# The opening of a delta-rule scan with two feed-forward blocks, rebuilt: second tile's Gram products to ScalarE, separate tiles for the second solve and the second q, another order of the first two steps

## The edit

Seven edits, all in the opening and the first feed-forward tile: ScalarE evicts and scales `kk` of the second tile during the first solve; the second solve gets tiles of its own (`sol_b1`, `sol_f1`, whose unit matrix ScalarE writes), and so does q of the second step (`qa1`); SyncE's queue is put in another order; y of the first step is produced with products of 64x64 after the state update, and `k_s(1)` no longer waits for it; y of the second step starts with the last heads; and the low halves of all weight pieces of the first block are computed on VectorE, in gaps of the opening and in the first tile.

```diff
-FIRST_PLAN = Plan(1, 8, 11, 13, 16, 19, 21, 24, 25, 26, 28)
+FIRST_PLAN = Plan(1, 10, 13, 15, 18, 21, 23, 26, 27, 28, 29)
...
-    START_HI = 3
-    POOL_LOW = 2
+    HIGH_AT = {0: 2, 1: 3, 2: 4, 3: 5, 8: 6, 9: 7}
...
@ SyncE: the queue after load_blocks(0)
-            load_v(0)
-            sp.wait_ge(s.qa_zero, 1)
             load_q(0)
-            load_swapped(0)
             load_k_first(2)
             load_k_first(3)
             store_beside(0, s.o0_stored)
             store_beside(1, s.o0_stored)
+            load_q(1)
+            load_v(0)
+            load_swapped(0)
             sp.wait_ge(s.nz_zero, 1)
             load_kn(0)
+            load_k(1)
             load_piece(0)
-            load_piece(1)
-            load_k(1)
+            sp.wait_ge(s.cg_ready, 3)
+            store_blocks(2, BLOCKS, s.b_stored)
+            sp.wait_ge(s.cg_ready, 4)
+            store_blocks(3, BLOCKS, s.b_stored)
+            store_beside(2, s.o_stored)
+            store_beside(3, s.o_stored)
             load_ob(0)
             load_ob(1)
+            load_blocks(1)
+            load_piece(1)
+            sp.dma_start(rows_of[2][:], kn[2]).then_inc(s.rows_in2, 16)
+            load_swapped(1)
             sp.wait_ge(s.fz_zero, 2)
-            sp.wait_ge(s.cg_ready, 3)
-            store_blocks(2, BLOCKS, s.b_stored)
             load_f1(0)
+            load_f1(1)
             load_fz(0, [1])
-            load_f1(1)
             load_fz(1)
-            sp.wait_ge(s.cg_ready, 4)
-            store_blocks(3, BLOCKS, s.b_stored)
-            load_blocks(1)
-            store_beside(2, s.o_stored)
-            store_beside(3, s.o_stored)
             load_v(1)
             load_piece(2)
...
-            load_q(1)
             load_kn(1)
-            load_swapped(1)
...
@ GpSimd
-            for i in range(POOL_LOW):
-                split_low(i)
-            for g in range(1, CYCLES):
+            pool.wait_ge(s.unit1_ready, 2)
+            pool.wait_ge(s.solb1_in, 16)
+            substitute(pool, nc.gpsimd, s.sol_link, 0, sol_b1, sol_f1, (d.sol_tmp[:],), one, s.solved)
+            for g in range(2, CYCLES):
                 solve(g)
...
@ TensorE
             def k_s(c):
...
-                pe.wait_ge(s.y_ready, 2 * c)
+                if c > 1:
+                    pe.wait_ge(s.y_ready, 2 * c)
...
+            def first_y():
+                pe.wait_ge(s.cg_ready, 4)
+                pe.wait_ge(s.w_ready, 2)
+                pe.wait_ge(s.a_ready, 2)
+                for j in range(ROWS):
+                    for r, h in TILES:
+                        at = slot(h, j)
+                        last = nc.tensor.matmul(first_y_out(r, j, h), sw_of(r, at)[half(1 - r)], d.qa[half(1 - r), r, at, :], start=True, stop=True)
+                last.then_inc(s.y_done, 1)
+
+            def second_y():
+                pe.wait_ge(s.y_ready, 2)
+                pe.wait_ge(s.w_ready, 4)
+                for at in (3, 2, 0, 1):
+                    for u in range(at, PAIRS, BP):
+                        for h in range(2):
+                            last = y_product(1, u, h, slice(0, P))
+                    if at == 2:
+                        last.then_inc(s.y67_done, 1)
+                last.then_inc(s.y_done, 1)
...
-            for c in range(4):
-                kk(c, 2 * c)
+            kk(0, 0)
+            kk(1, 2)
             qk(0, 0)
+            kk(2, 4)
+            kk(3, 6)
+            qk(1, 4)
             x_block(0, 2)
             x_block(1, 3)
             g_block(0, 2)
             f_d(0)
             g_block(1, 3)
             pe.wait_ge(s.sw_zero, 1)
-            y(0)
             su(0)
+            first_y()
             k_s(1)
-            qk(1, 0)
             f_d(1)
-            y(1)
+            second_y()
             su(1)
...
@ VectorE: after the first solve
-            take_kk(2, 4)
-            take_kk(3, 6)
             scale_v(0)
             take_qk(0, 0)
+            take_qk(1, 4)
+            sums(2)
+            scale_v(1)
+            norms(2)
             take_fd(0)
-            scale_v(1)
+            split_low(0, 0, 1)
             take_su(0)
+            split_low(0, 1, 2)
             take_ks(1)
-            take_qk(1, 0)
+            split_low(0, 2, 3)
             take_fd(1)
-            split_low(2)
-            sums(2)
-            norms(2)
+            split_low(1)
+            dve.wait_ge(s.y_done, 2)
+            dve.wait_ge(s.y_ready, 3)
+            nc.vector.tensor_copy(x_parts[half(1, HD), :, :, 1, :], y_parts[half(1, HD)]).then_inc(s.y_late, 1)
...
@ ScalarE
+            def take_kk(c, b0):
+                act.wait_ge(s.kk_done, c + 1)
+                act.wait_ge(s.c_ready, 2)
+                for u in range(PAIRS):
+                    at = c * PAIRS + u
+                    ins = nc.scalar.activation(cg_of[c][:, u, :], squares(b0)[:, u, :], ACT.Copy, scale=d.c_all[:, at:at + 1])
+                ins.then_inc(s.cg_ready, 1)
...
             root(1)
+            clear(qa1[:].rearrange("p h u t -> p (h u t)"), s.qa_zero)
+            clear(sol_f1[:].rearrange("p j i -> p (j i)"), s.unit1_ready)
+            act.wait_ge(s.unit1_ready, 1)
+            nc.scalar.activation(sol_f1[:].rearrange("p j i -> p (j i)")[:, 0:HALF * HALF:HALF + 1], one[:, 0].broadcast_to([P, HALF]),
+                                 ACT.Copy).then_inc(s.unit1_ready, 1)
+            take_kk(2, 4)
+            take_kk(3, 6)
             split_high(0)
...
             take_x(0, 2)
+            root(2)
             take_g(0, 2)
             take_x(1, 3)
-            split_high(2)
             take_g(1, 3)
-            take_y(0)
-            root(2)
-            take_y(1)
-            act.wait_ge(s.y_ready, 4)
+            first_take_y()
+            act.wait_ge(s.y67_done, 1)
+            nc.scalar.activation(d.y67[:, :, 1, :], both_y[:, KD * BATCH * CH:].rearrange("p (b t) -> p b t", b=BATCH), ACT.Copy).then_inc(s.y_ready, 1)
+            act.wait_ge(s.y_ready, 3)
             place_half(nc.scalar, 0, 0)
+            act.wait_ge(s.y_done, 2)
+            nc.scalar.activation(x_parts[half(0, HD), :, :, 1, :], y_parts[half(0, HD)], ACT.Copy).then_inc(s.y_ready, 1)
+            act.wait_ge(s.y_late, 1)
```

More of the change, by code:

```diff
@@ L148, in build @@
     half_win = {n: win_t[n] for n in ("win0", "win1")}
-    first = allocate(nc, renamed("fp", shared) | renamed("fp", half_win) | {"kz_first": ([P, PAIRS, CH], F32, 3), "room_in_win": ([P, 3 * PAIRS * CH], F32, 1)}
+    kept = {n: shared[n] for n in ("units_t", "x_raw")}
+    in_win = {"kz_first": ([P, PAIRS, CH], F32, 3), "sol_b1": ([P, HALF, HALF], F32, 1), "sol_f1": ([P, HALF, HALF], F32, 1),
+              "room_in_win": ([P, PAIRS * CH], F32, 1)}
+    first = allocate(nc, renamed("fp", kept) | {"qa1": ([P, 2, PAIRS, CH], F32, 1), "room_in_x": ([P, PAIRS * CH], F32, 1)}
+                     | renamed("fp", half_win) | in_win
                      | renamed("fp", {"wout0": wout_t["wout0"]}) | {"cg_first": ([P, PAIRS, CH], F32, 3),
@@ L163, in build @@
     rows_of = [*first["rows_first"], rows, rows, rows]
+    qa1, sol_b1, sol_f1 = first["qa1"], first["sol_b1"], first["sol_f1"]
     zero, one = d.units_t[:, 0:1], d.units_t[:, 1:2]
@@ L236, in whole @@
         def whole(i):
[L237 to L239 removed]
+            if i < FIRST_WB:
+                return s.wt_dve, i + 1
+            return s.wt_ready, i + 1 - FIRST_WB
         def pb(f):
@@ L287, in build, with qa_of, sol_of @@
         both_y = bank[:, 6:8, :].rearrange("p a n -> p (a n)")
+        y_parts = both_y[:, 0:KD * BATCH * CH].rearrange("p (k b t) -> p k b t", k=KD, b=BATCH)
         x_parts = d.x_raw[:].rearrange("p k (b s t) -> p k b s t", b=BATCH, s=STEPS)
+        def qa_of(c):
+            return qa1 if c == 1 else d.qa
+        def sol_of(i):
+            return (sol_b1, sol_f1) if i == 1 else (d.sol_b, d.sol_f)
         def units(c):
@@ L312, in load_k @@
             def load_k(c):
-                if c > 0:
+                if c == 2:
+                    sp.wait_ge(s.ks_done, 1)
+                elif c > 0:
                     sp.wait_ge(s.qk_done, c)
@@ L331, in load_q @@
             def load_q(c):
-                if c > 0:
+                if c < 2:
+                    sp.wait_ge(s.qa_zero, c + 1)
+                else:
                     sp.wait_ge(s.y_done, c)
                 for r in range(2):
-                    sp.dma_start(by_head(d.qa[half(r, HD), r]), features(qT, c, r)).then_inc(s.q_in, 16)
+                    sp.dma_start(by_head(qa_of(c)[half(r, HD), r]), features(qT, c, r)).then_inc(s.q1_in if c == 1 else s.q_in, 16)
             def load_kn(c):
@@ L483, in _ @@
             place_last_heads(0)
+            sp.wait_ge(s.kk_done, 4)
+            load_kg(4)
+            load_piece(4)
             load_q(2)
@@ L486, in _ @@
             load_swapped(2)
-            for i in range(5, FIRST_WB):
-                load_piece(i)
+            load_piece(5)
             def load_inverse(c):
@@ L509, in _ @@
```

(52 more changed lines are left out.)

40 lines of the change are left out of this document (19 added, 21 removed).

## What the kernel has to compute

```python
# batch 4, heads 8, seq 768, head_dim 48
k_n = k / (norm(k) + 1e-6)
for t in range(S):                       # state: [B, H, 48, 48], zero at first
    y[:, :, t] = einsum('bhd,bhde->bhe', q[:, :, t], state)
    v_old = einsum('bhde,bhd->bhe', state, k_n[:, :, t])
    state = state + beta[t] * einsum('bhd,bhe->bhde', k_n[:, :, t], v[:, :, t] - v_old)
x = y as [3072 tokens, 384]
h = maximum(x @ w_in, 0);  x = (h * h) @ w_out                      # 384 -> 2048 -> 384
h = maximum(maximum(x @ w1, x @ w2), x @ w3);  out = h @ w_out2     # 384 -> 768 -> 384
```

## The kernel as it stood

| | before |
|---|---|
| median of the runs | 913.17 us |
| the profiled execution's own time | 913.83 us |
| its span | 912.0 us |
| TensorE (PE) busy | 840.1 us, 92% |
| VectorE (DVE) busy | 437.9 us, 48% |
| ScalarE (ACT) busy | 266.1 us, 29% |
| GpSimd (POOL) busy | 257.4 us, 28% |
| mean DMA rate | 84 GB/s |

### One profiled run, no edit

One profiled execution on the slowest core, in us unless ns is written; L12 is line 12 of the kernel. 1 busy time (PEld: TensorE's weight loads), 2 busy tenths in 40 slices (PEclk: granted clock), 3 DMA queues, 4 the chain that ended last, 5 costly groups with the idle time before them and its releaser, 6 DMA issues.

```text
span 912.0 us, 20936 instructions
## 1 busy us (share of the span) xinstructions
PE 840.1 (92%) x9148; PEld 714.6 (78%) x9148; DVE 437.9 (48%) x664; ACT 266.1 (29%) x465; POOL 257.4 (28%) x369
## 2 busy tenths in 40 slices
PE   1265789999999999999999999999999999999998
PEld 1264568878888888878888888878988888898988
DVE  7925766665656565646355444443323231323231
ACT  2111542233224222332243234441222121122221
POOL 3159628814950693078100003520000000000000
PEclk9857889999999999999999999999999999999999
DMA  7989773174344345422612062102010102020000
GB/s 189 192 159 198 177 170 94 46 162 130 105 109 103 91 106 125 98 66 70 136 37 72 7 160 69 52 7 64 20 50 9 61 1 70 1 70 0 35 1 35
DMA packets 130972, 76.28 MB, mean 84 GB/s; under 512 B 96832, under 2 KB 112704, under 8 KB 130880
## 3 DMA queue, kind: packets, MB, share of 16 engines
q1 hardware_dynamic: 128096, 72.74, 32.7%
q10 hardware_dynamic: 2784, 2.20, 0.8%
HBM read 53.18 MB, written 20.45 MB: 81 GB/s over the span
## 4 chain that ended last, share of the span: by engine, by line
PE 86%; DVE 5%; DMA 3%; SPq 3%; ACT 1%; issue 1%; ACTq 0%; DVEq 0%
PE psum L73 26%; PE psum L77 25%; PE psum L74 25%; PE psum L629 2%; PE psum L714 2%; SPq L359 2%; PE psum L721 1%; PE psum L641 1%; PE psum L700 1%; DVE sol_f L114 1%; PE psum L645 1%; PE psum L650 1%; PE psum L614 1%; DMA raw_win<-in_w_in 1%; DMA dram_b<-cg_first 1%
## 5 line engine op out<-in xcount | busy, mean ns | idle before, releaser
L1033 DVE TENSOR_TENSOR sq<-relu 128x512 f32<-128x512 f32 x96 | 78.2, 814 | 135.0 <-ACT relu L1178 134.9
L77 PE MATMUL psum<-x_lo,wb 128*128 128x512 f32 x324 | 126.1, 389 | 0.0
L74 PE MATMUL psum<-x_hi,wb 128*128 128x512 f32 x324 | 126.1, 389 | 0.0
L73 PE MATMUL psum<-x_hi,wb 128*128 128x512 f32 x324 | 126.0, 389 | 0.0
L108 POOL TENSOR_TENSOR sol_tmp<-sol_b,sol_f 128x31 f32<-128x31 f32 (+15 forms) x155 | 90.8, 586 | 117.2 <-DMA sol_b<-dram_b 105.5
L73 PE MATMUL psum<-x_hi,win 128*128 128x512 f32 x288 | 116.2, 403 | 7.8 <-ACT x_hi L1168 7.1
L1178 ACT ACTIVATE relu<-psum 128x512 f32<-128x512 f32 x96 | 57.4, 598 | 206.8 <-PE psum L77 206.7
L73 PE MATMUL psum<-sq_hi,wout 128*128 128x512 f32 x288 | 114.8, 399 | 1.0 <-DVE sq_lo L1038 1.0
L77 PE MATMUL psum<-x_lo,win 128*128 128x512 f32 x288 | 113.4, 394 | 0.5 <-DVE x_lo L1022 0.5
L77 PE MATMUL psum<-sq_lo,wout 128*128 128x512 f32 x288 | 113.1, 393 | 0.5 <-issue 0.5
L74 PE MATMUL psum<-x_hi,win 128*128 128x512 f32 x288 | 113.3, 393 | 0.0
(11 more groups left out here) (103 smaller groups left out, 1214.3 us busy)
## 6 DMA issues: line engine op xcount, KB each, us to landing
kz<-in_kT SPq DMA_DIRECT2D x24, 192.0 KB, 3.5
v_t<-in_vn SPq DMA_DIRECT2D x12, 384.0 KB, 3.5
qa<-in_qT SPq DMA_DIRECT2D x24, 192.0 KB, 3.8
nz<-in_kn SPq DMA_DIRECT2D x24, 192.0 KB, 4.4
x2T<-x SPq DMA_DIRECT2D x6, 768.0 KB, 4.1
x_raw<-x2T SPq DMA_DIRECT2D x6, 768.0 KB, 5.1
out_dram<-o_t SPq DMA_DIRECT2D x24, 192.0 KB, 1.9
raw_wb<-in_w SPq DMA_DIRECT2D x18, 192.0 KB, 4.3
```

The lines of the kernel that those rows point to most:

```text
L73: nc.tensor.matmul(out, lhs_hi, rhs_hi, start=first, stop=False)
L74: nc.tensor.matmul(out, lhs_lo, rhs_hi, start=False, stop=False)
L77: return nc.tensor.matmul(out, lhs_hi, rhs_lo, start=False, stop=last)
L1033: nc.vector.tensor_tensor(d.sq[:], d.relu[:], d.relu[:], ALU.mult).then_inc(s.sq_ready, 1)
```

## Expected

TensorE was taken to bound the kernel from about 130 us on, so the opening's gain passes to the end. 913.2 less 14.7 (opening) and 5 (first feed-forward tile's stall) gave 893.5 us, range 886 to 900.

## Measured

The edit cost 0.54% of the run time.

The changed kernel takes 918.22 us (median of 8 runs, 917.2 to 923.14); the kernel before, beside it, 913.12 us (8 runs, 910.57 to 915.3). The ratio is 1.0054, 95% interval 1.0034 to 1.0074: about 5 us slower, where 20 us faster was forecast. The profiled execution took 917.2 us, its span is 915.4 us.

A forecast was written before the change was run, and what follows sets the result against it.

The forecast's parts named there:

- the shorter chain of the opening: Opening after the first solve, where the old path is serial: four terms bring the first feed-forward product forward, 14.7 us.
- its wait behind the eviction of y: Opening, k*S product of step two: TensorE's idle time behind y of step one goes, about 7.0 us.
- the q*k product taken out: Opening, step two: q*k and its masking on VectorE move into the solve's window, 3 us of 5 gained.
- the earlier eviction of y: Opening, y of step two: done at 88.6 us but evicted from 91.6 us behind a root; 3 us gained.
- the last heads first: Opening, y of step two: the last heads leave after half of the 3.4 us of y products, 1.7 us gained.
- The cost of the queue: Opening, SyncE: some 20 more transfers before the first solve's loads, about 0.5 us each; first X product 0 to 3 us later.
- the stall there: First feed-forward tile, 120 to 130 us: second inverse late, 4.7 us lost plus some 2.6 just before; 5 us taken back.
- The slower side: SyncE's queue holds back the first inverse and weights by over 20 us, the stall returns: about 918 us; chance 0.04.

## Review

### Why the prediction was wrong

It forecast 893.5 us; measured were 918.2. The sums for the shorter chain of the opening and for the first feed-forward tile were nearly right. What failed first is the sentence they hung on: that TensorE is busy without a gap from about 130 us on, so that the opening adds to the end nearly microsecond for microsecond.

**The main cause: the gain ran into the third solve.** The inverse of the third tile (the third solve) is computed on GpSimd, and in the old kernel its result was there just before TensorE needed what hangs on it. In the new kernel TensorE leads by 12.7 us at the end of the first feed-forward tile, while the third solve starts later than before (137.3 instead of 134.7 us) and lasts longer (50.0 instead of 45.6 us), so that it ends 7 us later (187.4 instead of 180.2). Behind it SyncE's queue stores the inverse, loads it, and only then loads the k of chunk 7, the second half of the fourth tile. TensorE waits 9.5 us for that k and starts its Gram product at 204.7 us; the old kernel started it at 204.3. With the third solve cut to half its steps (its result is then incomplete) the changed kernel took 908.9 us; the kernel before, with the same cut, took 914.1 us, unchanged. A full engine in the old trace said that nothing was late there. It did not say how near it was to being late: the solve had 3.3 us to spare before the queue came to its store, and k landed 1.0 us before its product.

**Why slower and not just equal: the clock.** At chunk 7's Gram product the two kernels are level (0.4 us apart). One feed-forward step later the new one is 4.1 us behind, and it ends 3.4 us behind in the profile and 5.1 in the medians. TensorE's granted clock was 0.50 from 200 to 210 us, the stretch in which the wait ended, and 0.85 from 210 to 220, where the kernel before had 1.00. These are its two levels, 1.2 and 2.4 GHz: in the first stretch it was at the lower throughout, in the second partly. The Gram product took 1.98 instead of 1.16 us. The Trainium skill, page "TensorE: Matmul & The Clock Gate", section "What's actually happening", says that the throttled state is the default and that activity releases it. The trace agrees: 0.97 in the ten microseconds with the wait's beginning, 0.50 in the next ten, 1.00 again later with the engine busy. A shorter wait was no sure way out. With the weights moved (below) the wait was 2.8 us, the clock stayed at 1.00 and the same product took 1.16 us. With the solve cut to half the wait was 2.8 us too, the clock fell to 0.50 behind it, the product took 1.48 us, and the next step came 9.7 us behind it instead of 6.7. Why the one and not the other stays open.

**Why the third solve started late: the weights.** The change, in lines that the cut diff leaves out, also moves the loads of two weight pieces (1.6 MB) to the place just ahead of the small stores that the third solve needs. The four stores took 4.97 us to issue, and 2.10 us with the pieces moved behind them. Then the solve's load went out 6.3 us earlier, the solve started 4.9 us earlier and ended 6.3 us earlier, chunk 7's product came 6.3 us earlier, and the clock gave 3.6 us more. This one move took the kernel to 908.1 us, 0.6% faster than before. Moving only the late k ahead in the queue gave 1.3 us, no more than the noise between sets of runs, since the next thing in that queue became the wait.

**Opening, term by term.** From the first X product (the first product that needs the first inverse) to the first feed-forward product it became 16.2 us shorter (45.4 to 29.2), where 14.7 us were forecast. Up to the k*S product of step two it was 6.8 us (7.0 forecast, for its wait behind the eviction of y); from there to the y product of step two 4.4 us (3 forecast, for the q*k product taken out), of which 0.8 us is the k*S product itself, 1.15 us at a granted clock of 1.00 instead of 1.96 us at 0.50; from there to the first feed-forward product 5.0 us (3 and 1.7 forecast, for the earlier eviction of y and the last heads first). This mechanism was right. The cost of the queue was mis-sized: 0 to 3 us were allowed for some 20 more transfers in front of the first inverse, at about 0.5 us each. It was 9.7 us (the X product at 61.4 instead of 51.7 us). By count they were 16, but up to the first load of that inverse issuing took 13 us more, and SyncE had stood idle for only 5 us there before. 0.5 us each held when nothing was in the way; with the DMA engines full (a DMA share of 1.16 from 36 to 44 us) the eight block stores alone took 9.5 us to issue. So 6.5 us arrived, not 14.7.

**First feed-forward tile.** 5 us were taken back for the stall there; the lead grew from 6.5 to 12.7 us, by 6.2. This term was right.

**The border of the tiles.** Not in the sum: the first step of the second tile came 8.2 us behind the last of the first instead of 4.9, because the later plan puts the fourth tile's norms on VectorE ahead of the low half of the block's input. The wait for it is 2.4 us (0.5 before), and the half clock behind it makes some 1.4 us more. So 3.3 of the 12.7 us were lost before the wait for k. With the norms moved ahead the border took 4.1 us, though the whole kernel did not gain from it (911.2 us against 908.1, both with the weights moved). Alone it made no difference: with the whole old plan, which also cures the border, the changed kernel took 919.1 us.

**The slower side as named.** The prediction put it at 918 us, by a queue that holds back the first inverse and the weights by over 20 us and a return of the old stall. The number fits by luck and the mechanism does not: the first inverse was 9.7 us late, the old stall went away (9.66 of 10 us busy from 120 to 130), the weights did not hold TensorE, and the loss came one tile later.

**What passes when the gate moves.** With the two weight pieces behind the stores, an opening whose first feed-forward product stands at 88.3 us brought 908.1 down to 904.1 us. With the third tile's blocks first as well, the wait for chunk 7's k was gone, its product came 11.6 us earlier than in the kernel before, and the kernel took 903.7 us, 1.2% under the kernel before and 1.6% under the change as made. So what was forecast of the opening does reach the end where no gate stands in its way. Halving the third solve shows the next gate: the solve ended at 161.5 us, but the queue came to its store at 174.0 and TensorE still waited 2.8 us for k.

**What stays open.** Why the third solve takes 50.0 instead of 45.6 us. VectorE was 79% busy beside it, before 65%. The Trainium skill, page "SBUF — State Buffer", section "Who interferes with whom", names one port pair that VectorE and GpSimd lock against each other, and a lock of that kind would fit. But no run here shows it. In the changed kernel and nine versions of it the solve took 47.1 to 51.3 us with VectorE at 77 to 82%, and the one version that was to lighten VectorE, by splitting weights earlier, left it at 78% over the whole solve (51.3 us). Nor was it tried whether a third solve split over two engines would lift the rest.

### What to carry to other kernels

A full engine in the old trace tells what bounds it now, not how far a gain will carry. For every producer that works ahead of it (here a 46 us solve on GpSimd and the 20 transfers behind it), read when its result came and when it was needed, and read the same for each link of the chain behind it: a gain reaches the end only as far as this slack, and a change that makes the producer later (here by 7 us) takes from it. A gain that runs into such a gate can come out slower than none, since here the engine fell to the lower clock while it waited. And order a queue by the deadline of the longest chain behind each transfer: large loads that nobody read for another 18 us cost 10 us here by standing ahead of four small stores.

### What the runs showed of the hardware that was not expected

- The issue of a transfer is no constant: four block stores took 2.10 us to issue with no weights in flight, 4.97 us beside 1.6 MB of weights, and a single one 4.4 us where the DMA share was 1.16 (36 to 44 us).
- A wait of 9.5 us was followed by a clock of 0.50 and cost about 4 us more than itself. Short waits were not safe either: one of 2.4 us at the border of the tiles was followed by products of 0.63 instead of 0.39 us for some 3 us, and of two waits of 2.8 us before the same product one was followed by 1.00 and one by 0.50, which cost 3 us more than the wait.
- A transfer issued by ScalarE is as late as ScalarE's program: two loads of 64 KB waited until 70.5 us behind a split whose weights had not landed, TensorE waited 18.2 us for them, and the kernel went to 924.0 us.
